# Other routing batches, the last routing ahead of the weight splits, and W_out's pieces side by side

## Chip, cores and metric

One NeuronCore of one Trainium2 chip runs the whole program. The metric is the device time in microseconds (us) of one execution; lower is better. A profiled execution comes with it. In the profile PE is TensorE (matmuls), PEld its weight loads, DVE is VectorE, ACT is ScalarE, POOL is GpSimd and SP is SyncE; a name with a q (SPq, POOLq) is the queue on which that engine issues DMAs.

## What is computed

Three stages follow each other, all in float32. First chunked local attention with eight memory keys, then a top-1 mixture of experts, then a dense layer with an ELU-like function between two matrices:

```python
# attention: 4 batches x 8 heads x 768 tokens, head_dim 64; chunks of 32, 16 to the left, 8 to the right, 8 memory keys
scores = scale * q_c @ k_full.T ;  a = exp(scores - max) / (sum + 1e-9) ;  out = a @ v_full
# mixture of experts: N = 3072 tokens, D = 512, E = 8, F = 1024
logits = x @ w_gate + modality_bias[modality_id]
e_idx = argmax(logits) ;  gate_w = softmax(logits)[e_idx]
out[mask] = gate_w[mask, None] * (maximum(x[mask] @ w1[e], 0.0) @ w2[e])      # for each expert e
# dense: d_ff = 2048
h = x @ w_in ;  g = where(h > 0, h, exp(minimum(h, 0)) - 1) ;  return g @ w_out
```

## The kernel before

**Precision.** Every large matmul is done as three fast ones: each operand is split into a high part and the low part that is left over, and high x high, high x low and low x high are added up in PSUM. A weight piece of 128 x 2048 is split by a conversion and a subtraction. For the first expert ScalarE (`high_w`, L834) and VectorE (`low_w`, L1087) split; for the later experts and for W_in and W_out GpSimd does both (L463 and L465, L486 and L488, L500 and L502).

**Attention** runs over 24 tiles of 128 tokens. SyncE loads q, k (L337) and v (L343) of a tile into one of three buffers. TensorE does for tile s: scores of s + 1 (L536), transposes of the probabilities (L546), transposes of x of tile s - 1 (L555), the gate logits of tile s - 2 (L567) and the outputs (L579). VectorE divides by the sum of the exponents (`divide`, L998) and writes x into one of 12 slots of a row buffer; for tile 12 and later it waits until the slot's old row block has been scattered.

**Routing** is done in four batches of six tiles. VectorE takes the logits, chooses an expert per token (`take_logits`, `choose`, L1007 to L1021), ScalarE takes the exponents (`weigh`, L828), VectorE tags each row with its gate weight and its token (`tag`), TensorE counts ranks (`ranks_in`, L589 and L590), VectorE makes of them each token's row in a DRAM tensor xs that is sorted by expert (`take_ranks`, `place`, L1035 to L1043). GpSimd then scatters the batch to xs, one indirect DMA per tile (L426). These steps lag: the batch of tiles 12 to 17 is chosen at tile 19 and placed at tile 20. After tile 21 TensorE counts the tokens per expert (`count`, L595), and VectorE picks the fullest expert as the first one (`pick_first`, L1051 to L1059). SyncE loads its W1 in two pieces (L349), waits for the scatters of 18 tiles, and loads the rows of its first two items (L354). GpSimd loads its W2 (L443) and then scatters the last six tiles, which are routed behind the loop over the tiles.

**Experts.** An item is a block of 128 rows of one expert; there are 26 here. For an item TensorE transposes the rows (`turn_rows`, L623), does layer 1 in two halves of 512 columns (`layer1`, L639 to L641), transposes h (`turn_h`, L648) and does layer 2 (L655 to L657), the latter for the item before. ScalarE converts (`high_x` L838, `high_h` L846), applies ReLU (L842) and stores a finished item to ys (`store`, L853); VectorE makes the low parts (`low_x` L1092, `low_h` L1098), copies the two tag columns (L1094), multiplies by the gate weight (`take_y`, L1109) and copies the token's number (L1110). Between its splits VectorE builds the tables of items (L1127 to L1198) from the counts. SyncE first writes eight blocks of padding behind the experts' rows (L370), then loads the rows of item 2 and on (L360). Items 0 to 2 are written out ahead of a loop over the rest. Each engine works through its own list in the order in which it is written, and waits on semaphores.

**From the experts to the dense layer.** W holds two sets of expert weights of 16384 columns each; W_in takes the lower half of it, W_out the upper one, where the last expert's weights lie here: W1 high, W1 low, W2 high, W2 low, 4096 columns each. W_out's high half lies ahead of its low half, so its first piece already covers W1 and W2. GpSimd therefore splits W_out only after the last layer 2 (L495). ScalarE copies the last item's h to a fixed place (L915), TensorE transposes the first rows of ys (L731) and that h (L738), VectorE casts the row numbers (L1223).

**Dense.** Six groups of 512 tokens. For each of 16 blocks f of 128 hidden columns TensorE does `up` (12 matmuls, L759 to L761), ScalarE and VectorE the function (L928, L930; L1253, L1256, L1258, L1260), and TensorE `down` of block f - 2 (12 matmuls, L767 to L769). `down` waits for the split of its W_out piece; piece m holds blocks 4m to 4m + 3. VectorE copies finished rows (L1244), GpSimd scatters them to the output (L510). At the very end the matmuls of blocks 14 and 15 of the last group stand behind one wait for both.

## Time and profile before

| | |
|---|---|
| time, median of 3 runs | 1060.23 us (1059.72 to 1061.53) |
| profiled execution | 1058.07 us, span 1056.3 us, granted clock 0.978 |
| PE busy | 988.2 us (94%) |
| DVE busy | 466.1 us (44%) |
| ACT busy | 259.3 us (25%) |
| POOL busy | 175.5 us (17%) |
| DMA | 88.26 MB |

The span is what the profiler records from the first to the last instruction; the profiled execution's own time is 1.8 us longer. A busy share is a mean over all stages: attention fills the first 124 us, the items run to 491 us, the dense layer to the end. The granted clock is TensorE's: 1.0 is its full level of 2.4 GHz, 0.5 the lower one of 1.2 GHz.

### The profile page before, as it was taken

The page shows a single profiled execution, that of the slowest core. Times are in us where ns is not written, and L with a number is a line of the kernel's source. Part 1 is how long each engine was busy: PE and PEld are TensorE (multiplying, and loading weights), DVE is VectorE, ACT ScalarE, POOL GpSimd, SP SyncE. Part 2 cuts the span into 40 slices and gives each one's busy share as a digit, 9 for nine tenths or more (in the row PEclk, how much of TensorE's full clock was granted, in tenths as well). Part 3 has the DMA queues.
Part 4 walks back from the last instruction along what each step waited for, and adds up shares of the span by engine and source line. Part 5 has one row for each costly group of instructions (what it writes and reads, how often), then busy time and mean ns, then how long its engine had stood idle before and what let it go on. Part 6 is the DMA issues. An engine that isn't in the chain of part 4 may idle for free.

```text
span 1056.3 us, 16496 instructions
## 1 busy us (share of the span) xinstructions
PE 988.2 (94%) x5904; PEld 809.6 (77%) x5905; DVE 466.1 (44%) x844; ACT 259.3 (25%) x405; POOL 175.5 (17%) x122
## 2 busy tenths in 40 slices
PE   5988677999999999996899999999999999999995
PEld 4877555788888888885688888888888888888884
DVE  5765564422222322224754545454454545445442
ACT  2433331222222222222122223222222222222220
POOL 3022225600064640003700100010010001001001
PEclk9999878999999999999999999999999999999998
DMA  7999837411143341111201101010110101001001
GB/s 258 334 339 322 295 102 218 163 49 40 40 129 120 98 141 40 42 68 52 88 1 40 40 1 41 1 40 1 41 40 0 40 0 40 0 0 40 1 1 40
DMA packets 29773, 88.26 MB, mean 84 GB/s; under 512 B 4512, under 2 KB 4512, under 8 KB 29728
## 3 DMA queue, kind: packets, MB, share of 16 engines
q1 hardware_dynamic: 16432, 49.27, 14.0%
q0 software_dynamic: 8736, 31.49, 8.7%
q10 hardware_dynamic: 4560, 6.88, 1.7%
q8 instruction: 31, 0.51, 0.2%
q14 instruction: 14, 0.11, 0.0%
HBM read 66.08 MB, written 21.54 MB: 83 GB/s over the span
## 4 chain that ended last, share of the span: by engine, by line
PE 83%; DMA 6%; DVE 5%; SPq 2%; issue 2%; ACT 2%; POOL 1%; ACTq 0%; DVEq 0%; POOLq 0%
PE duo L759 8%; PE duo L760 8%; PE duo L761 8%; PE duo L639 4%; PE duo L640 4%; PE duo L641 4%; PE solo L655 4%; PE solo L657 4%; PE solo L656 4%; PE solo L767 4%; PE duo L769 4%; PE duo L767 4%; PE duo L768 4%; PE solo L769 4%; PE solo L768 4%; DMA W_plain<-in_qk 3%
## 5 line engine op out<-in xcount | busy, mean ns | idle before, releaser
L759 PE MATMUL duo<-mem_r,W 128*128 128x512 f32 x384 | 154.4, 402 | 6.3 <-DVE mem L1258 6.3
L760 PE MATMUL duo<-mem_r,W 128*128 128x512 f32 x384 | 152.3, 397 | 0.0
L761 PE MATMUL duo<-mem_r,W 128*128 128x512 f32 x384 | 151.6, 395 | 0.0
L928 ACT ACTIVATE mem<-mem 128x512 f32<-128x512 f32 x96 | 60.7, 632 | 292.6 <-DVE mem L1253 292.6
L1253 DVE TENSOR_SCALAR mem<-duo 128x512 f32<-128x512 f32 x96 | 66.4, 691 | 132.2 <-PE duo L761 131.5
L510 POOL DMA_INDIRECT out<-staging,mem x24 | 23.4, 974 | 503.6 <-DVE staging L1244 499.0
L1260 DVE TENSOR_TENSOR mem_r<-mem,mem_r 128x512 fp32r<-128x512 f32 x96 | 69.0, 719 | 66.9 <-ACT mem_r L930 66.9
L639 PE MATMUL duo<-W,mem_r 128*128 (+1 forms) x208 | 86.9, 418 | 5.9 <-DVE mem_r L1092 3.5
L930 ACT ACTIVATE mem_r<-mem 128x512 fp32r<-128x512 f32 x96 | 60.6, 632 | 127.9 <-DVE mem L1258 127.9
L759 PEld LDWEIGHTS duo<-mem_r,W 128*128 128x128 f32 x384 | 72.7, 189 | 24.1 <-issue 7.9
L842 ACT ACTIVATE mem<-duo 128x512 f32<-128x512 f32 x52 | 31.1, 598 | 234.2 <-PE duo L641 234.2
L655 PE MATMUL solo<-W,mem_r 128*128 (+1 forms) x208 | 84.9, 408 | 3.6 <-issue 3.6
L761 PEld LDWEIGHTS duo<-mem_r,W 128*128 128x128 f32 x384 | 72.5, 189 | 17.5
L760 PEld LDWEIGHTS duo<-mem_r,W 128*128 128x128 f32 x384 | 72.9, 190 | 15.6
L640 PE MATMUL duo<-W,mem_r 128*128 (+1 forms) x208 | 84.3, 405 | 0.0
L641 PE MATMUL duo<-W,mem_r 128*128 (+1 forms) x208 | 84.3, 405 | 0.0
L657 PE MATMUL solo<-W,mem_r 128*128 (+1 forms) x208 | 82.7, 398 | 0.0
L656 PE MATMUL solo<-W,mem_r 128*128 (+1 forms) x208 | 82.6, 397 | 0.0
L1256 DVE TENSOR_SCALAR mem<-mem 128x512 f32<-128x512 f32 x96 | 51.9, 540 | 67.0 <-ACT mem L928 67.0
L767 PE MATMUL duo<-W,mem_r 128*128 128x512 f32 x192 | 75.5, 393 | 1.3 <-DVE mem_r L1260 1.3
L767 PE MATMUL solo<-W,mem_r 128*128 128x512 f32 x192 | 76.4, 398 | 0.0
L769 PE MATMUL duo<-W,mem_r 128*128 128x512 f32 x192 | 75.7, 394 | 0.0
(185 smaller groups left out, 1559.9 us busy)
## 6 DMA issues: line engine op xcount, KB each, us to landing
W_plain<-in_qk SPq DMA_DIRECT2D x48, 384.0 KB, 5.5
W_plain<-in_v SPq DMA_DIRECT2D x48, 260.0 KB, 4.9
staging<-in_moe_w POOLq DMA_DIRECT2D x8, 1024.0 KB, 6.9
mem<-xs SPq DMA_DIRECT2D x27, 257.0 KB, 2.7
ys<-mem ACTq DMA_DIRECT2D x26, 256.5 KB, 3.7
mem<-ys SPq DMA_DIRECT2D x6, 1026.0 KB, 5.4
staging<-in_moe_w_in POOLq DMA_DIRECT2D x4, 1024.0 KB, 6.5
staging<-in_moe_w_out POOLq DMA_DIRECT2D x4, 1024.0 KB, 6.3
```

What stands on the lines that cost most here:

```text
L639: nc.tensor.matmul(psH[:, n, :], xh[j][:, kk, :], w_high, start=(kk == 0), stop=False)
L640: nc.tensor.matmul(psH[:, n, :], xh[j][:, kk, :], w_low, start=False, stop=False)
L641: done = nc.tensor.matmul(psH[:, n, :], xl[j][:, kk, :], w_high, start=False, stop=(kk == KD - 1))
L655: nc.tensor.matmul(psY[j][:, :], hh[:, kk, :], w_high, start=(kk == 0), stop=False)
L656: nc.tensor.matmul(psY[j][:, :], hh[:, kk, :], w_low, start=False, stop=False)
L657: done = nc.tensor.matmul(psY[j][:, :], hl[:, kk, :], w_high, start=False, stop=(kk == KF - 1))
L759: nc.tensor.matmul(psA[f % 2], w_in_at(0, kk, f), gxh[j][:, kk, :], start=(kk == 0), stop=False)
L760: nc.tensor.matmul(psA[f % 2], w_in_at(0, kk, f), gxl[j][:, kk, :], start=False, stop=False)
L761: done = nc.tensor.matmul(psA[f % 2], w_in_at(1, kk, f), gxh[j][:, kk, :], start=False, stop=(kk == KD - 1))
L767: nc.tensor.matmul(psR[t], gh[f % 4][:, rows_t], w_out_at(0, f), start=(f == 0), stop=False)
L768: nc.tensor.matmul(psR[t], gh[f % 4][:, rows_t], w_out_at(1, f), start=False, stop=False)
L769: return nc.tensor.matmul(psR[t], gl[f % 4][:, rows_t], w_out_at(0, f), start=False, stop=(f == KF2 - 1))
```

## The change

- Routing goes by batches of 8, 8, 4 and 4 tiles. Batches are placed at tiles 10, 18 and 22, the last one behind the loop. The first expert is picked after tile 19, from the first 16 tiles. The row buffer keeps 12 slots.
- SyncE waits for the scatters of 16 tiles before it loads the first rows; the loads of the first W2 move from GpSimd's queue to SyncE's, behind these rows.
- The first rows are turned into another PSUM bank, ahead of the gate of tile 23. ScalarE converts them before it splits weights. VectorE does the last routing ahead of its first weight split, and the tables ahead of the splits of W2 and of `low_h(0)`. TensorE does item 0's layer 1 with the high weights of both pieces first, then with the low ones.
- The two small copies of an item (tags, token number) move from VectorE to ScalarE.
- ScalarE stores an item at the start of the next item but one, as before in order, but the store of the last but one item comes behind the copy of the last h and two conversions.
- W_out's pieces have high and low side by side; the first two are split after the last layer 1, the others after the last layer 2.
- At the end, block 14's matmuls stand ahead of the wait for block 15.

The diff, cut to its core:

```diff
-ROUTE_STEPS = 14
-LOGIT_LAG = TPB + 1
-RANK_LAG = TPB + 2
-FIRST_AT = 2 * TPB + RANK_LAG + 1
-X_BUFS = 2 * TPB
+ROUTES = ((0, 8), (8, 8), (16, 4), (20, 4))
+FIRST_ROUTE = 1
+X_BUFS = 12
+LOGITS_AT, RANKS_AT = ({at + n - 1 + lag: b for b, (at, n) in enumerate(ROUTES)} for lag in (2, 3))
+FIRST_AT = sum(ROUTES[FIRST_ROUTE]) + 3
...
-            at = 2 * PART + PART * low + D * f
+            at = 2 * PART + PIECE * (2 * (f // PER) + low) + D * (f % PER)
...
-            for n in range(X_BUFS):
-                sp.wait_ge(scattered[n], 16 * (2 if n < TPB else 1))
+            for g in range(sum(ROUTES[FIRST_ROUTE])):
+                sp.wait_ge(scattered[g % X_BUFS], 16 * (g // X_BUFS + 1))
             first = sp.value_load(first_row[0:1, 0:1], min_val=0, max_val=XS_ROWS - REGION)
             for i in range(FIRST_ITEMS):
                 sp.dma_start(rows[i], xs[bass.ds(first + P * i, P), :]).then_inc(rows_loaded[i], 16)
+            for n in range(PIECES):
+                sp.dma_start(*w2_piece(w2, first_raw(PIECES + n), e, n)).then_inc(first_staged[PIECES + n], 16)
...
-            wait_alone(pool, layer2_done, items + 1, pool_seen)
+            wait_alone(pool, h_done, items * 2 + 1, pool_seen)
             for m in range(LAST_PIECES):
-                at = 2 * PART + PIECE * m
-                high, low = W[:, at:at + PIECE], W[:, at + PART:at + PART + PIECE]
+                if m == LAST_PIECES // 2:
+                    wait_alone(pool, layer2_done, items + 1, pool_seen)
+                at = 2 * PART + 2 * PIECE * m
+                high, low = W[:, at:at + PIECE], W[:, at + PIECE:at + 2 * PIECE]
...
             turn_rows(0, 0, 0)
+            gate(N_TILES - 1)
             pe.wait_ge(xh_ready, 1)
             pe.wait_ge(xl_ready, 1)
-            layer1(0, RANK, 0, by_piece=True)
-            ranks_in(BATCH - 1)
-            layer1(0, RANK, 1)
+            pe.wait_ge(split_high, 1)
+            layer1_first(0, 0)
+            ranks_in(N_ROUTES - 1)
+            pe.wait_ge(split_high, 2)
+            layer1_first(1, 0)
+            pe.wait_ge(split_done, 1)
+            layer1_first(0, 1)
+            count(N_ROUTES - 1)
+            pe.wait_ge(split_done, 2)
+            layer1_first(1, 1, last=True)
             turn_rows(1, 1, 0)
-            count(BATCH - 1)
...
+            down(n, KF2 - 2)
             pe.wait_ge(gh_ready, KF2 * (n + 1))
             pe.wait_ge(gl_ready, KF2 * (n + 1))
             for t in range(GROUP):
-                down_rows(n, KF2 - 2, t)
                 down_rows(n, KF2 - 1, t).then_inc(row_done, 1)
...
+            high_x(0, 0)
             high_w(0)
-            high_x(0, 0)
+            weigh(N_ROUTES - 1)
             high_w(1)
-            weigh(BATCH - 1)
             relu(0, 0, 0)
...
             def item(i, j):
+                store(i - 2)
                 relu(i, j, 0)
                 high_h(i - 1)
                 relu(i, j, 1)
                 high_x(i + 1, 1 - j)
-                store(i - 1)
...
+            act.wait_ge(h_ready, items * 2)
             nc.scalar.activation(h[0], last_h, ACT.Copy).then_inc(h_moved, 1)
             high_gx(0, 0, 0)
             high_gx(0, 0, 1)
+            store(items - 2)
             high_h(items - 1)
...
+            low_x(0, 0)
+            take_logits(N_ROUTES - 1)
+            choose(N_ROUTES - 1)
+            tag(N_ROUTES - 1)
             low_w(0)
-            low_x(0, 0)
+            take_ranks(N_ROUTES - 1)
+            place(N_ROUTES - 1)
             low_w(1)
-            take_logits(BATCH - 1)
-            choose(BATCH - 1)
-            tag(BATCH - 1)
-            low_w(2)
-            take_ranks(BATCH - 1)
-            place(BATCH - 1)
-            low_x(1, 1)
-            low_w(3)
...
+            low_x(1, 1)
...
+            low_w(2)
+            low_w(3)
+            low_h(0)
```

## Rows read from the trace of the kernel before

**Rows 1.** The page's second part, granted TensorE clock in 40 slices:
```profile
PEclk9999878999999999999999999999999999999998
```

**Rows 2.** Timeline of PE: start us, us, engine, line, tiles, count, idle time before:
```profile
122.38 1.91 PE L567 MATMUL solo<-mem 128*128 128x8 f32 x16
134.04 1.09 PE L623 MATMUL solo<-mem 128*128 128x128 f32 x4 [9.75 <-DMA mem<-xs]
...
156.51 0.40 PE L655 MATMUL solo<-W,mem_r 128*128 128x512 f32 x1
...
174.66 0.63 PE L623 MATMUL solo<-mem 128*128 128x128 f32 x4 [1.73 <-DMA mem<-xs]
...
186.62 0.49 PE L639 MATMUL duo<-W,mem_r 128*128 x1 [1.81 <-DVE mem_r L1092]
```

**Rows 3.** The chain that ended last, 84 to 134 us: start us, us, what:
```profile
84.44 10.27 DMA W_plain<-in_qk
...
117.55 8.92 DMA xs<-mem
...
127.51 6.39 DMA mem<-xs
```

**Rows 4.** Timeline of POOL, first scatters of the third and fourth batch:
```profile
111.22 0.96 POOL L426 DMA_INDIRECT xs<-mem  x1 [22.87 <-DVE mem L1043]
...
147.87 1.03 POOL L426 DMA_INDIRECT xs<-mem  x1 [27.76 <-DVE mem L1043]
```

**Rows 5.** Timeline of DVE: dividing tiles 18 and 23, a low half, low x:
```profile
100.80 0.69 DVE L998 TENSOR_TENSOR mem<-duo,mem 128x512 f32<-128x512 f32 x1
...
121.14 0.69 DVE L998 TENSOR_TENSOR mem<-duo,mem 128x512 f32<-128x512 f32 x1
...
137.66 2.29 DVE L1087 TENSOR_TENSOR W<-W_plain,W 128x2048 fp32r<-128x2048 f32 x1 [1.10 <-ACT W L834]
...
147.62 0.69 DVE L1092 TENSOR_TENSOR mem_r<-solo,mem_r 128x512 fp32r<-128x512 f32 x1
```

**Rows 6.** Timeline of SP: issue of the first W1 and of the padding:
```profile
116.28 2.25 SPq L349 DMA_DIRECT2D W_plain<-in_moe_w  x2
...
151.57 9.79 SPq L370 DMA_DIRECT2D xs<-mem  x8
```

**Rows 7.** Timeline of PE, from the last item to the dense layer:
```profile
481.17 1.97 PE L738 MATMUL duo<-mem 128*128 128x128 f32 x8 [4.83 <-ACT mem L915]
...
485.83 0.49 PE L655 MATMUL solo<-W,mem_r 128*128 x1 [1.17 <-issue]
...
499.59 0.46 PE L759 MATMUL duo<-mem_r,W 128*128 128x512 f32 x1 [2.25 <-DVE mem L1258]
...
507.60 0.47 PE L759 MATMUL duo<-mem_r,W 128*128 128x512 f32 x1 [2.16 <-DVE mem L1258]
```

**Rows 8.** Timeline of ACT, the copy of the last h:
```profile
480.06 1.06 ACT L915 ACTIVATE mem<-mem 128x1024 f32 x1 [9.48 <-issue]
```

**Rows 9.** Timeline of POOL, first and last operation of W_out's split, eight in all:
```profile
491.88 1.89 POOL L500 TENSOR_SCALAR W<-staging 128x2048 fp32r<-128x2048 f32 x1 [110.16 <-PE solo L657]
...
516.60 4.92 POOL L502 TENSOR_TENSOR W<-staging,W 128x2048 fp32r<-128x2048 f32 x1
```

**Rows 10.** Busy time in a stretch: PE, PEld, DVE, ACT, POOL, clock, DMA share, GB/s:
```profile
491.00:522.00 31.00, 25.42 (x99) 19.22 (x97) 22.93 (x17) 4.43 (x7) 28.57 (x10) 0.94 0.31 110
```

**Rows 11.** Timeline of ACT, the high half of a weight piece:
```profile
135.66 1.90 ACT L834 ACTIVATE W<-W_plain 128x2048 fp32r<-128x2048 f32 x1
```

**Rows 12.** Two lines' instructions: duration in ns, least, median, most; first and last start:
```profile
L1256 DVE TENSOR_SCALAR mem<-mem x96: 426/428/3257, 495.9 to 1037.5; 128x512 f32<-128x512 f32 x96
...
L1094 DVE COPY mem<-mem x27: 157/160/3245, 136.4 to 471.2; 128x2 f32 x23, 128x2 f32<-128x2 f32 x4
```

**Rows 13.** Timeline of POOL, first and last of the last four stores:
```profile
1043.45 0.96 POOL L510 DMA_INDIRECT out<-staging,mem  x1 [74.64 <-DVE staging L1244]
...
1047.57 0.96 POOL L510 DMA_INDIRECT out<-staging,mem  x1 [0.44 <-issue]
```

More of the change, by code:

```diff
@@ L371, in _ @@
             sp.wait_ge(pads_written, 16 * E)
-            for n in range(TPB, X_BUFS):
+            for n in range(X_BUFS):
                 sp.wait_ge(scattered[n], 32)
@@ L587, in ranks_in @@
                     pe.wait_ge(slots_ready, b)
-                rk = rk_ps.rearrange("p (e t) -> p e t", e=E)
-                nc.tensor.matmul(rk, before, chosen[:, :, 1:TPB + 1], start=True, stop=False)
-                nc.tensor.matmul(rk, ones, earlier[:, :, 0:TPB], start=False, stop=True).then_inc(ranked, 1)
+                nc.tensor.matmul(rk_ps, before, chosen[:, :, 1:R_MAX + 1], start=True, stop=False)
+                nc.tensor.matmul(rk_ps, ones, earlier[:, :, 0:R_MAX], start=False, stop=True).then_inc(ranked, 1)
             def count(b):
@@ L901, in _ @@
             high_x(3, 1)
-            store(1)
             with act.Fori(1, N_ITEMS // 2 + 1) as m:
@@ L1023, in tag @@
             def tag(b):
-                of_x = slice(b % 2 * TPB, b % 2 * TPB + TPB)
-                c.link(nc.vector.tensor_copy(x[:, of_x, D + 1], token[:, b * TPB:b * TPB + TPB]))
+                at, n = ROUTES[b]
+                cut = min(at + n, (at // X_BUFS + 1) * X_BUFS)
+                runs = [(first, end) for first, end in ((at, cut), (cut, at + n)) if first < end]
+                for first, end in runs:
+                    c.link(nc.vector.tensor_copy(x[:, first % X_BUFS:(end - 1) % X_BUFS + 1, D + 1], token[:, first:end]))
```

155 lines of the change are left out of this document (86 added, 69 removed).

## The prediction

> **What bounds the kernel now.** I read the busy shares by slice first, then the timelines of the two places where they drop, then the chain of waits to see who is late there. In the slices of the page the TensorE clock stands at its full level except in the first fifth, in the slice around 480 and in the last one [rows 1]. Between 200 and 470 us, and from 525 to 1035 us, TensorE is without a gap; what is done there can't be shortened by this change, since it takes no matmul away. So only three stretches matter: the end of attention up to the fourth item of the expert loop (121 to 187 us), the passage from the last item to the dense layer with its first groups (476 to 522 us), and the tail.
>
> In the first stretch TensorE ends the gates of the last tiles at 124.3 and stands until 134.04, waiting for the first expert's rows [rows 2]. The chain says why [rows 3]: the last row scatter of the third routing is issued at 117.55 and lands 8.92 us later, and the load of the rows behind it takes 6.39 us, because 4 MB of first-expert weights go through the DMA engines then. The third routing's scatters begin at 111.22 [rows 4], the first weights are issued at 116.28 [rows 6]. Behind it TensorE waits again for the third item's rows until 174.66, and the fourth item starts at 186.62 [rows 2].
>
> In the second stretch TensorE is idle for 4.83 us before 481.17, waiting for the copy of the last item's h [rows 7]; ScalarE makes that copy only at 480.06, as it first waits at the store of the item before [rows 8]. The last second layer runs from 485.83 to 491.5 [rows 7]. Only then does GpSimd split W_out, from 491.88 to 521.52 [rows 9], and beside it TensorE has 25.42 us of work in 31.0 us at a granted clock of 0.94 [rows 10].
>
> **The change, part by part.**
>
> *Routing by 8, 8, 4, 4 and the first choice from 16 tiles.* Before, the batch that must be in DRAM before the first rows are loaded is placed after tile 20 and is six scatters; afterwards it is placed after tile 18 and is eight. Tile 18 is divided at 100.80 [rows 5]. GpSimd needs 0.96 us for a scatter plus 0.30 of issue, so the eight take 10.1 us where six took 7.6.
> When tile 18 comes is a matter of DMA. The loads of attention alone nearly fill the DMA engines (1.29 MB per tile of about 3.8 us), so every scatter (0.26 MB) inside that stream is paid: around each of the first two batches a load of q and k takes 8.5 to 10.3 us to land, where 5.5 is the median (the longer one in [rows 3]), and I count 11 us of standstill for 12 scatters, 0.9 each. Up to tile 18 only eight scatters are now ahead, four fewer: 3 to 4 us gained there; given back partly, as eight more come while the loads of the last four tiles run (0 to 3 us; three tiles are prefetched). The change also adds a wait: a slot of the row buffer is free for tiles 12 and 20 only when the scatter of tiles 0 and 8 has landed, two tiles after its routing instead of four. The scatter needs 7 to 9 us to land, two tiles take 7.6, so VectorE is held there by 1 to 3 us, and the scores of the next tile are queued behind. For tile 12 I count nothing, since the stream of loads holds it anyway; for tile 20 I take 2. Tile 18 then is divided near 97, tile 23 near 119.3 instead of 121.14 [rows 5] (bounds 117.5 and 122.5).
> The eight scatters run from about 98.6 to 108.5, the last lands 7 to 10 us after its issue, at 119 by the longer value, as the weights now go out beside it near 108 instead of 116.28. SyncE needs 1 us behind that to issue the rows. Their own load had W2 beside it, on GpSimd's queue; now W2 is behind the rows on SyncE's queue, so 3 to 6.4 us [rows 3]; I take 4.5. The first rows are in at 124.5 instead of 134.04: 9.5 us (bounds 6.5 and 10.7; attention's own end, at 121.5, is not far behind as the next bound).
>
> *The last routing ahead of the splits.* Call T the start of turning the first rows (134.04 before, 124.5 after). Nothing of this moves the scatters of the first items; it moves the order of VectorE, ScalarE and TensorE behind T. ScalarE converts x first, then splits the first weight piece, 1.9 us [rows 11]; VectorE does low x, fourteen small links of routing (some 3 us), two low halves of 2.29 us each [rows 5], interleaved with them. The last scatters get their places at T+8.5 instead of T+13.5. But TensorE's first item now ends with the matmuls on the low weights, which need both low halves: layer 1 of item 0 is done at T+12, as against T+11.3. ScalarE's high half of W2's first piece comes behind its relu and ahead of the second rows, so low x of item 1 ends at T+15.7 instead of 148.3, that is T+14.3 [rows 5]. Then VectorE has 3 us of tables and both low halves of W2 (4.6 us) before low h of item 0, which ends at T+24.3; TensorE starts layer 2 of item 0 at T+24.7 instead of 156.51, T+22.5 [rows 2]. Loss: 2.2 us.
> From there TensorE is the bound in both: 16.4 us to the end of item 1's layer 2. Before, it then stood 1.73 us for the third item's rows [rows 2]; these hang on eight writes of padding, 9.79 us of issuing from 151.57 [rows 6] and two DMAs of some 6 us behind them. Now the writes start at T+11 instead of T+17.5, and the rows are there at T+34, 7 us before they are needed. So turning the third rows goes from T+40.6 to T+41.2, a net loss of 0.6, and the stretch gains 9.5 − 0.6 = 8.9 us. What hides the W2 load behind the rows is TensorE's first item: it is needed at T+12 and lands some 8 us after T.
>
> *The store taken out of the end of an item, the tags copied by ScalarE.* Inside the loop the order stays the same, one item's store before the next item's relu, and each item is 12.5 us of TensorE without a gap; the copies (0.2 us each on ScalarE, which waits some 8 us an item) cost nothing. At the last item the copy of h no longer stands behind the store: ScalarE has it done by 474.5. Next late is VectorE: its take of y ends at 476.6, the loop's exit costs it 1.4 us, then ids, two low halves and low h end at 480.7. Layer 2 starts at 481.1 instead of 485.83 [rows 7]: 4.7 us.
>
> *W_out side by side, half split under the last item.* W_out's first two pieces now cover only the last expert's W1, free at 469.6; GpSimd splits them from 470 to 484.4, the third from 487.2, and is done at 500.8, 14 us after layer 2 instead of 30 [rows 9]. TensorE doesn't wait for W_out itself but for VectorE: a step of 0.43 us takes up to 3.26 when GpSimd works [rows 12], and it sets both gaps of 2.25 and 2.16 us [rows 7], besides two smaller ones and a stretch at the clock's lower level (1.2 GHz; its matmuls 0.43 us apart instead of 0.23). The third and fourth piece still lie under the first two groups, so a gap of 2.5 and one of 1.5 stay, and the other 4.6 of 8.6 us go, 3.2 if the clock falls again. I take 4.2. The same shared work now lies beside the last item: there VectorE's operations have an operand in PSUM, but for the cast of the ids. A copy of two columns from SBUF took 3245 ns instead of 157 beside GpSimd [rows 12].
> The Trainium skill (GPSIMD Engine Reference, Specifications) speaks against this edit: GpSimd shares its SBUF interfaces with VectorE, with contention for VectorE's instructions in a 2-port mode or with two SBUF inputs; by that rule the cast could be held too, and the sum would be 1.5 us smaller if it meets a conversion, up to 4.6 if it meets a subtraction.
>
> *The tail.* TensorE uses its last wait for the matmuls of the step before and ends 1.3 us earlier, but the first row block is complete a little later than now, and then GpSimd's four stores, 1043.45 to 1047.57 [rows 13], at their own least spacing of 1.3 us, end where they did. Nothing, within 0.3 us.
>
> Sum: 8.9 + 4.7 + 4.2 = 17.8 us. The profiled execution took 1058.07 us (span 1056.3); it would be 1040.3. The other runs lie about 2.2 above it (median 1060.23), so the forecast is 1042.4 us; 1039 to 1046 with the bounds above.
>
> **The rivals.**
> *Attention pays for the bigger batches.* Both waits on a slot (tiles 12 and 20) add to the loads' standstill, and eight scatters beside weights and the last loads land late: attention ends 3 us later, the first rows come at 129. For it: DMA is full in these slices. Against: a held tile lets loads catch up. First stretch 4 instead of 8.9: 1047.3.
> *The cast of the ids waits for GpSimd* as the two-column copy does, until one of its operations (1.9 or some 4.6 us long [rows 9]) ends; layer 2 starts 3 us later: 1045.4. Against: a one-column copy beside GpSimd took 0.14 us, and the cast's elements lie apart.
> *More than the sum.* With fewer gaps the clock doesn't fall in the four episodes between 148 and 191 us, which cost about 1.5 us each; three saved: 1037.9.
> *It doesn't do what it says.* Eight scatters end where six did, so the first rows come at 132 or later, and GpSimd's work only moves: with 2.5 + 0 − 0.6 and the gaps refilled, within 2 us of 1060.2.
> *Slower.* Behind T everything is now chained to the first rows: the last gate follows their transposes on TensorE, the logits follow low x on VectorE, the exponent follows the first split on ScalarE, then padding and all later rows. Each us that T is late counts in full, where before the splits and the routing went on meanwhile. It decides from T = 142, and at T = 145 the time is 1063. The last scatter would have to land after 138; those of now land 7 to 9 us after issue.
>
> **How the numbers follow.** Forecast 1042.4: 0.60. Attention pays: 0.16. Cast: 0.08. More than the sum: 0.11. No effect: 0.02. Slower: 0.03. The range takes in the first three cases and part of the fourth, 1038 to 1048.5. A difference of 0.2% (2.1 us) is about what a measurement of this kernel can tell from none: faster 0.95, same 0.02, slower 0.03.
>
> **What would show it.** Tile 23 divided near 119 and tile 20 held for its slot; the first rows turned near 124.5 and TensorE's gap before them 2 to 3 us; layer 2 of item 0 at T+24.7; no wait on a DMA before the third rows; the first layer 2 after the loop 4.7 us earlier against the loop's end; two gaps of VectorE's making after it, not four; the last four stores 1.3 us apart. It is wrong if the first rows come after 128, if the cast takes over 1 us, or if the loop's items are not 12.5 us.

## The result and the profile after

The changed kernel took 1046.24 us (median of 4 runs, 1042.85 to 1048.13) where the kernel before took 1060.88 on the same chip: ratio 0.986, 95% interval 0.983 to 0.989. Run again on another chip it took 1042.89 (1038.58 to 1049.42) against 1064.21: 0.979 (0.975 to 0.984). The gain is 14.6 us by the first comparison and 21.3 by the second, and single runs spread over some 11 us, which will matter below.

The profiled execution after took 1046.88 us with a span of 1045.1 us, that is 11.2 less than the 1056.3 of before. Its chain of waits near the end of attention, only the two pieces that matter:

```profile
106.03 1.42 SPq L343
107.49 9.23 DMA W_plain<-in_qk
```

The late one is no longer the last row scatter and the rows behind it [rows 3]; it is the load of q and k for tile 23, the last one. The timeline of TensorE (start, length, engine, line, and in brackets the idle time before and who ended it), from there to the fourth item:

```profile
116.77 1.94 PE L539 MATMUL duo<-W_plain 128*32 128x128 f32 x32 [4.04 <-DMA W_plain<-in_qk]
118.64 1.12 PE L549 MATMUL solo<-mem 128*128 128x128 f32 x4
...
122.99 1.96 PE L582 MATMUL duo<-W_plain,mem 128*32 128x130 f32 x32
126.30 0.66 PE L558 MATMUL solo<-mem 128*128 128x128 f32 x4 [0.49 <-DVE mem L1023]
...
130.09 0.66 PE L558 MATMUL solo<-mem 128*128 128x128 f32 x4 [1.32 <-DVE mem L1023]
...
131.40 0.63 PE L623 MATMUL solo<-mem 128*128 128x128 f32 x4
...
156.29 0.47 PE L667 MATMUL solo<-W,mem_r 128*128 128x512 f32 x1 [0.15 <-issue]
...
172.61 0.60 PE L623 MATMUL solo<-mem 128*128 128x128 f32 x4
...
183.08 0.49 PE L651 MATMUL duo<-W,mem_r 128*128 x1 [1.91 <-DVE mem_r L1126]
```

The first rows are turned at 131.40 (134.04 in [rows 2]), and TensorE has no gap before them: attention itself ends just there. The scores at 116.77 are those of tile 23 (TensorE makes them ahead of the outputs of tile 22), and they take 1.94 us. The windows (length, then the busy time of PE, PEld, DVE, ACT and POOL with counts, the granted clock, the DMA share, GB/s) say why:

```profile
95.00:105.00 10.00, 8.65 (x166) 7.60 (x164) 8.35 (x30) 3.59 (x7) 1.51 (x2) 1.00 0.86 307
105.00:115.00 10.00, 7.74 (x160) 6.81 (x160) 7.67 (x28) 3.73 (x7) 6.16 (x7) 1.00 1.00 357
115.00:125.00 10.00, 8.23 (x85) 7.13 (x86) 2.67 (x9) 2.01 (x4) 0.00 (x0) 0.51 0.97 341
```

While the eight scatters run (the POOL column) the DMA engines are full; TensorE stands 4.04 us, and then it is busy 82% of the next 10 us at half the clock. VectorE's divisions (L1023) of tiles 18, 20, 22 and 23, with the later one's slot wait, and SyncE's queue:

```profile
101.36 0.69 DVE L1023 TENSOR_TENSOR mem<-duo,mem 128x512 f32<-128x512 f32 x1
...
109.52 0.69 DVE L1023 TENSOR_TENSOR mem<-duo,mem 128x512 f32<-128x512 f32 x1 [0.22 <-DMA xs<-mem]
...
125.55 0.69 DVE L1023 TENSOR_TENSOR mem<-duo,mem 128x512 f32<-128x512 f32 x1
129.35 0.69 DVE L1023 TENSOR_TENSOR mem<-duo,mem 128x512 f32<-128x512 f32 x1
```

```profile
112.76 1.02 SPq L355 DMA_DIRECT2D W_plain<-in_moe_w  x2
122.08 0.89 SPq L360 DMA_DIRECT2D mem<-xs  x2
123.07 1.75 SPq L362 DMA_DIRECT2D W_plain<-in_moe_w  x2
```

The rows are issued at 122.08, so they wait for TensorE and not TensorE for them.

The passage to the dense layer: TensorE, then ScalarE, VectorE and GpSimd.

```profile
471.77 1.04 PE L750 MATMUL solo<-mem 128*128 128x128 f32 x8
...
478.46 0.79 PE L667 MATMUL solo<-W,mem_r 128*128 x1 [0.27 <-issue]
...
485.05 0.39 PE L778 MATMUL duo<-mem_r,W 128*128 128x512 f32 x1
...
493.14 0.47 PE L778 MATMUL duo<-mem_r,W 128*128 128x512 f32 x1 [2.24 <-DVE mem L1290]
```

```profile
468.87 1.06 ACT L939 ACTIVATE mem<-mem 128x1024 f32 x1 [1.76 <-issue]
```

```profile
472.25 0.75 DVE L1142 TENSOR_SCALAR mem<-solo,mem 128x512 f32<-128x512 f32 x1 [4.51 <-PE solo L669]
474.33 1.44 DVE L1255 CAST mem<-mem 128x4 int32<-128x4 f32 x1 [1.33 <-issue]
```

```profile
466.11 1.90 POOL L503 TENSOR_SCALAR W<-staging 128x2048 fp32r<-128x2048 f32 x1 [87.95 <-PE duo L653]
468.10 4.63 POOL L505 TENSOR_TENSOR W<-staging,W 128x2048 fp32r<-128x2048 f32 x1
...
473.82 1.92 POOL L503 TENSOR_SCALAR W<-staging 128x2048 fp32r<-128x2048 f32 x1
475.82 4.55 POOL L505 TENSOR_TENSOR W<-staging,W 128x2048 fp32r<-128x2048 f32 x1
...
485.43 1.90 POOL L503 TENSOR_SCALAR W<-staging 128x2048 fp32r<-128x2048 f32 x1 [3.96 <-PE solo L669]
...
494.11 4.89 POOL L505 TENSOR_TENSOR W<-staging,W 128x2048 fp32r<-128x2048 f32 x1
```

The copy of h (L939) is done at 469.9, before the loop's last take of y. W_out is ready at 499.0, 13.95 us after the last layer 2 instead of 30, and one gap of 2.24 us is left of four. But the cast of the ids takes 1.44 us, and it ends at 475.77, with GpSimd's conversion (475.74).

The two profiles side by side, as the stretches add up to the span:

| stretch | before | after | gain |
|---|---|---|---|
| start to first rows turned (T) | 134.04 | 131.40 | 2.64 |
| T to the fourth item | 52.58 | 51.68 | 0.90 |
| fourth item to the first transpose of the dense layer | 288.69 | 288.69 | 0 |
| from there to the last layer 2 | 10.52 | 6.69 | 3.83 |
| last layer 2 | 5.67 | 6.59 | -0.92 |
| from its end to the last low half of the dense layer | 547.87 | 543.10 | 4.77 |
| from there to the end | 16.93 | 16.95 | 0 |

The last low half counts from its start (1028.15 after). 8.6 us come from the stretches behind T, and in the changed kernel these repeat: in its second profile they are 51.84, 288.70, 6.69, 6.43 and 543.08. T doesn't repeat. So the experiments ask two things: what sets T, and whether each of the later edits has the gain that this table gives it.

### The profile page after: what moved, and what is told of

Same layout as the page of the kernel before. It is cut to its first block, busy times and chain, and to the rows that moved or that the text cites. A ratio compares the mean times of both kernels' runs of the same rounds, so it can differ in the third digit from the quotient of the medians.

```text
span 1045.1 us, 16479 instructions
## 1 busy us (share of the span) xinstructions
PE 989.7 (95%) x5904; PEld 812.7 (78%) x5905; DVE 447.4 (43%) x794; ACT 267.1 (26%) x458; POOL 173.7 (17%) x120
## 4 chain that ended last, share of the span: by engine, by line
PE 89%; DMA 4%; DVE 2%; ACT 1%; issue 1%; SPq 1%; POOL 0%; DVEq 0%; POOLq 0%; ACTq 0%
PE duo L779 9%; PE duo L778 9%; PE duo L780 8%; PE solo L667 5%; PE solo L668 5%; PE solo L669 5%; PE duo L651 5%; PE duo L653 5%; PE duo L652 5%; PE solo L786 4%; PE duo L788 4%; PE solo L788 4%; PE solo L787 4%; PE duo L787 4%; PE duo L786 4%; DMA W_plain<-in_qk 4%
## 5 line engine op out<-in xcount | busy, mean ns | idle before, releaser
L1285 DVE TENSOR_SCALAR mem<-duo 128x512 f32<-128x512 f32 x96 | 66.3, 691 | 135.6 <-PE duo L780 135.2
L1292 DVE TENSOR_TENSOR mem_r<-mem,mem_r 128x512 fp32r<-128x512 f32 x96 | 66.6, 694 | 67.0 <-ACT mem_r L955 67.0
L651 PE MATMUL duo<-W,mem_r 128*128 (+1 forms) x200 | 82.1, 411 | 7.0 <-DVE mem_r L1126 7.0
L653 PE MATMUL duo<-W,mem_r 128*128 (+1 forms) x200 | 80.2, 401 | 0.0
L652 PE MATMUL duo<-W,mem_r 128*128 (+1 forms) x200 | 80.0, 400 | 0.0
L786 PE MATMUL solo<-W,mem_r 128*128 128x512 f32 x192 | 76.4, 398 | 0.0
L788 PE MATMUL duo<-W,mem_r 128*128 128x512 f32 x192 | 75.7, 394 | 0.0
L788 PE MATMUL solo<-W,mem_r 128*128 128x512 f32 x192 | 75.5, 393 | 0.0
L787 PE MATMUL duo<-W,mem_r 128*128 128x512 f32 x192 | 75.4, 393 | 0.0
L786 PE MATMUL duo<-W,mem_r 128*128 128x512 f32 x192 | 75.4, 393 | 0.0
```

What stands on the lines that cost most here:

```text
L651: nc.tensor.matmul(psH[:, n, :], xh[j][:, kk, :], w_high, start=(kk == 0), stop=False)
L652: nc.tensor.matmul(psH[:, n, :], xh[j][:, kk, :], w_low, start=False, stop=False)
L653: done = nc.tensor.matmul(psH[:, n, :], xl[j][:, kk, :], w_high, start=False, stop=(kk == KD - 1))
L786: nc.tensor.matmul(psR[t], gh[f % 4][:, rows_t], w_out_at(0, f), start=(f == 0), stop=False)
L787: nc.tensor.matmul(psR[t], gh[f % 4][:, rows_t], w_out_at(1, f), start=False, stop=False)
L788: return nc.tensor.matmul(psR[t], gl[f % 4][:, rows_t], w_out_at(0, f), start=False, stop=(f == KF2 - 1))
```

## The experiments

In each profile I read T, the time from the division of tile 18 to that of tile 23 (5 tiles), TensorE's waits for q and k within it, and its lowest granted clock in steps of 5 us from 105 to 130. "Beside" is how many scatters go out after tile 18 and before the last loads; in the kernels with eight the last one or two go out just behind these. The last column is the median where there were four runs, else the one time.

| kernel | beside | tile 18 | 18 to 23 | waits for q, k | lowest clock | T | us |
|---|---|---|---|---|---|---|---|
| before | 0 | 100.80 | 20.3 | 0 | | 134.04 | 1058.07 |
| r5_before | 0 | 102.30 | 21.5 | 0 | | 136.33 | 1056.93 |
| after | 8 | 101.36 | 28.0 | 4.04 | 0.50 | 131.40 | 1046.24 |
| r1_after | 8 | 99.84 | 30.9 | 3.91 | 0.50 | 133.94 | 1042.89 |
| r6_wout_late | 8 | 98.12 | 27.0 | 2.10 | 0.50 | 127.20 | 1047.56 |
| r7_store_first | 8 | 99.83 | 30.5 | 4.06 | 0.50 | 133.56 | 1051.31 |
| r8_ids | 8 | 96.12 | 22.8 | 2.13 | 0.62 | 120.94 | 1032.88 |
| r10_ids | 8 | 98.85 | 26.2 | 2.76 | 0.74 | 127.14 | 1041.45 |
| r12_tail | 8 | 103.43 | 26.6 | 2.54 | 0.50 | 133.22 | 1047.49 |
| r9_paced | 4, 1, 3 | 95.37 | 28.4 | 2.02 | 0.50 | 127.01 | 1041.58 |
| r3_6648 | 4 | 102.49 | 24.1 | 2.90 | 0.66 | 128.66 | 1047.55 |
| r4_hold | 4 | 101.01 | 24.6 | 1.92 | 0.50 | 128.79 | 1043.31 |
| r11_hold_ids | 4 | 96.65 | 24.2 | 2.10 | 0.50 | 124.02 | 1042.47 |
| r2_six | 0 | 104.43 | 20.8 | 0 | | 134.08 | 1045.64 |

**The changed kernel again** (r1_after), no edit.

> The changed kernel once more, to see how much its attention stage varies. Both theories: 1044 to 1048 us; tile 23 divided between 126 and 131 us, one wait of some 4 us for q and k in the last four tiles, first rows turned between 129 and 133 us.

Measured: 1042.89 us, ratio 0.979 (0.975 to 0.984). Behind T everything repeats within 0.2 us. T is 133.94, 9.4 later than I had forecast and 2.5 later than in the first profile, with the same signature: a wait of 3.91 us for tile 23's q and k (the expectations call it tile 22's), then a clock of 0.50 to 130 us. Its four runs took 1049.42 (profiled, clock over the span 0.972), 1044.67 (0.975), 1038.58 (0.981) and 1041.11 (0.985). The profiled one is the slowest here, so one profile of this kernel says little about T. The median lies 1.1 us below the range that I expected, T 0.9 us above it.

**Batches of six** (r2_six): all the other parts of the change stay.

```diff
-ROUTES = ((0, 8), (8, 8), (16, 4), (20, 4))
-FIRST_ROUTE = 1
-ROUTE_STEPS = (14, 16, 15, 14)
+ROUTES = ((0, 6), (6, 6), (12, 6), (18, 6))
+FIRST_ROUTE = 2
+ROUTE_STEPS = (14, 14, 14, 14)
```

> The changed kernel with the routing batches of before (four of six tiles, first expert from 18). Theory A, the eight scatters beside the loads of the last tiles starve attention: tile 23 is divided near 121.5 again, the rows of 18 tiles come later in exchange, near 131, so the time stays at 1046 us. Theory B, one of the other edits (order of TensorE behind the loop, the loads on SyncE's queue) delays the end of attention: tile 23 stays near 129 and the time rises to 1050 or more, as rows and attention are both late.

Measured: 1045.64 us (1044.40 to 1050.03), ratio 0.983 (0.979 to 0.986). On that chip r1_after had 1042.89, and the intervals overlap. My theory A (tile 23 near 121.5, rows near 131) had both marks too early by 3 to 4 us, and its time, 1046, was met. The rows bind again, as in the kernel before, while attention ends undisturbed at the full clock. TensorE, then the windows:

```profile
134.08 1.11 PE L623 MATMUL solo<-mem 128*128 128x128 f32 x4 [6.62 <-DMA mem<-xs]
```

```profile
105.00:115.00 10.00, 9.68 (x187) 8.55 (x179) 7.69 (x27) 3.99 (x8) 0.00 (x0) 1.00 0.90 285
115.00:125.00 10.00, 8.89 (x170) 7.87 (x169) 6.41 (x22) 4.19 (x8) 5.76 (x6) 1.00 0.66 206
125.00:135.00 10.00, 2.37 (x17) 2.29 (x18) 0.90 (x2) 0.60 (x1) 0.00 (x0) 0.69 0.82 266
```

The rows are issued at 131.15, 2.9 us before they are turned: with W2 behind them their load is short (6.39 in [rows 3]). So bigger batches exchange 6.6 us of waiting for rows against a wait for q and k and a lower clock. What they gain can't be told from none by these medians (2.75 us between them).

**Batches of 6, 6, 4, 8** (r3_6648), the first expert still chosen from 16 tiles and the rows still waiting for 16 scatters, but only four of these run beside the last loads.

```diff
-ROUTES = ((0, 8), (8, 8), (16, 4), (20, 4))
-FIRST_ROUTE = 1
-ROUTE_STEPS = (14, 16, 15, 14)
+ROUTES = ((0, 6), (6, 6), (12, 4), (16, 8))
+FIRST_ROUTE = 2
+ROUTE_STEPS = (14, 14, 15, 14)
```

> The changed kernel with batches of 6, 6, 4 and 8: the same 16 tiles are placed at tile 18, but only four scatters are left to do then. Theory A: no load of q and k in the last four tiles takes 9 us, tile 23 is divided near 122, the first rows are turned near 125, and the time is 1040 us. Rival: what starves attention is any scatter or the earlier first weights beside the last loads; then tile 23 is divided after 127 and the time stays within 2 us of 1046.

Measured: 1047.55 us (1044.78 to 1050.07), ratio 0.986 (0.982 to 0.990). T is 128.66. The step from tile 18 to 23 lies between the others: 24.1 us with four scatters beside it, 20.3 to 21.5 with none, 22.8 to 30.9 (mean 27.4) in the seven profiles with eight. The first rows at 125 and the 1040 us of my theory A didn't come; the time is the rival's.

**The second batch's last four scatters held** (r4_hold) until the scores of tile 22, the last but one, are made: the same scatters, but four of them go out behind the issue of the last loads (from 110.31, where these are issued by 109.94).

```diff
                 for g in range(at, at + n):
+                    if g == X_BUFS:
+                        pool.wait_ge(scored, N_TILES - 1)
```

> The changed kernel with the scatters of tiles 12 to 15 held until the scores of tile 22 are done; those of tiles 8 to 11 go as before. Theory A, bytes of scatters in the stream of loads: the wait before tile 22's scores shrinks from 4 us to under 1.5, tile 23 is divided near 122, the first rows come near 129 as their scatters end later, 1044 us. Rival, the stall has nothing to do with these bytes: tile 23 still near 129, rows later still, 1049 us.

Measured: 1043.31 us (1042.72 to 1044.44), ratio 0.981 (0.978 to 0.985). Tile 18 to 23 takes 24.6 us, and T is 128.79, although four scatters go out later than in the changed kernel. With r3_6648 this shows that attention's end sets T and not the last scatter, and it goes with the view that scatters inside the stream of loads stretch it: four fewer than in the changed kernel, with the first weights as early, and the stretch is some 3 us shorter than the mean with eight. One profile with eight (r8_ids, 22.8) is shorter still. The step from four scatters to none (r2_six) also moves the first weights, from 112.76 in the changed kernel to 120.39, and what they cost beside the last loads was not varied alone. In the time it is the same as r1_after on that chip (1042.89).

**The kernel before once more** (r5_before), a single run, no edit.

> The kernel before once more, for its trace. If all the spread between executions comes from the loads of attention, the stretch from the turning of the first rows to the last store is that of the first trace within 0.5 us (913.5 us), and the first rows are turned anywhere between 133 and 143 us. Rival: the spread is in the dense layer or the items; then that stretch differs by over 1 us.

Measured: 1056.93 us, span 1055.2. T is 136.33, the fourth item 49.09 us behind it instead of 52.58. So the kernel before has a spread too, of 2.3 us in T and of 3.5 behind it, and the 0.9 gained there in my table is less than that. The rival of my expectation holds: from the first rows to the last store it is 910.1 us, 3.4 less than in the first profile. TensorE has no wait for the third rows here and turns them at T+38.7, not T+40.6. Counted against this profile the change gains 4.9 us in T and 5.2 behind it, where my table has 2.6 and 8.6.

**W_out split late again** (r6_wout_late): side by side as in the change, but all four pieces behind the last layer 2.

```diff
-            wait_alone(pool, h_done, items * 2 + 1, pool_seen)
+            wait_alone(pool, layer2_done, items + 1, pool_seen)
             for m in range(LAST_PIECES):
-                if m == LAST_PIECES // 2:
-                    wait_alone(pool, layer2_done, items + 1, pool_seen)
```

> The changed kernel, but all of W_out is split only after the last layer 2, as before. Theory: two gaps and a stretch of low clock come back in the first groups, so that from the end of the last layer 2 to the last step of the function it takes 547.9 us again instead of 543.1; but with GpSimd idle the cast of the ids takes 0.16 us instead of 1.44, and the last layer 2 starts 5.3 us after the first rows of the dense layer are turned instead of 6.7 and runs at full clock (5.7 us instead of 6.5). So 2.5 us longer from those rows on. Rival: the cast was long for another reason, and the split costs the full 4.8.

Measured: 1047.56 us in a single run. The gaps of before are back (TensorE):

```profile
489.12 0.47 PE L776 MATMUL duo<-mem_r,W 128*128 128x512 f32 x1 [2.23 <-DVE mem L1288]
497.13 0.47 PE L776 MATMUL duo<-mem_r,W 128*128 128x512 f32 x1 [2.15 <-DVE mem L1288]
505.15 0.47 PE L776 MATMUL duo<-mem_r,W 128*128 128x512 f32 x1 [0.66 <-DVE mem L1288]
512.21 0.47 PE L776 MATMUL duo<-mem_r,W 128*128 128x512 f32 x1 [1.20 <-DVE mem L1288]
```

From the end of the last layer 2 to the last low half it is 547.80 us again (543.10 in the changed kernel, 547.87 before). So the early split is worth 4.7 us there, and what it costs is seen on VectorE: without GpSimd beside it the same cast takes 0.17 us and layer 2 starts 5.66 us behind the first transpose instead of 6.69.

```profile
470.77 0.17 DVE L1253 CAST mem<-mem 128x4 int32<-128x4 f32 x1 [1.33 <-issue]
```

Its last layer 2 took 7.17 us (6.59 after, 5.67 before), so the lower clock there is not the cast's doing alone. From the first transpose to the last low half it is 4.3 us longer than in the changed kernel, where I had expected 2.5.

**The store ahead of the copy of h** (r7_store_first).

```diff
             act.wait_ge(h_ready, items * 2)
+            store(items - 2)
             nc.scalar.activation(h[0], last_h, ACT.Copy).then_inc(h_moved, 1)
...
             high_gx(0, 0, 1)
-            store(items - 2)
```

> The changed kernel with the store of the last but one item ahead of the copy of the last h again. Theory: ScalarE waits for VectorE's product at this store, the copy comes some 5 us later, and the last layer 2 starts 9 to 10.5 us after the first rows of the dense layer are turned instead of 6.7. Rival: ScalarE's loop exit is what made the copy late; then 7 us or less.

Measured: 1051.31 us in a single run, T 133.56. ScalarE's copy comes at 477.05, 3.0 us behind the first transpose (2.9 ahead of it in the changed kernel), and layer 2 starts at +7.93 instead of +6.69:

```profile
475.48 0.20 ACT L873 ACTIVATE mem<-mem 128x1 f32 x1 [6.08 <-DVE mem L1142]
476.49 0.35 ACTq L876 DMA_DIRECT2D ys<-mem  x1
477.05 1.06 ACT L940 ACTIVATE mem<-mem 128x1024 f32 x1 [1.36 <-issue]
```

That lies between my theory (9 us or more) and its rival (7 or less). Moving the store alone is worth 1.2 us. The kernel before needs +10.52, so 2.6 of the 3.8 us come from the rest of the rewritten exit (the copies of an item on ScalarE, the order of VectorE); which of these it is I didn't separate.

**The ids cast column by column** (r8_ids, a single run; r10_ids, the same kernel in four runs).

```diff
-                nc.vector.tensor_copy(ids[j], gx[:, :, D]).then_inc(ids_ready, 1)
+                for t in range(GROUP):
+                    done = nc.vector.tensor_copy(ids[j][:, t:t + 1], gx[:, t, D:D + 1])
+                done.then_inc(ids_ready, 1)
```

> The changed kernel with the cast of the four ids done as four casts of one column. Theory, VectorE is held only for instructions that can take both of its SBUF ports, and one column can't: four times 0.14 us, none held beside GpSimd, the last layer 2 starts 5.6 us after the first rows of the dense layer are turned instead of 6.7, and its clock does not fall, 5.7 us instead of 6.5. Rival, any copy from SBUF is held beside GpSimd: still 6.7 us or more.

> The kernel after with the cast of the ids as four one-column copies, timed now in rounds. Theory A: the cast is worth 1.1 us by itself and the rest of what the single look of it showed (1032.88 us, first rows at 120.94) was the spread of the attention stage from run to run: median 1040 to 1044, first rows anywhere from 121 to 134. Theory B (the cast changes the placing of something early): the first rows come below 124 again and the time is 1033 to 1036.

Measured: 1032.88 us in the single run, but 1041.45 (1039.00 to 1048.50) in the four, ratio 0.984 (0.979 to 0.990). The local effect is there in both, in spite of GpSimd's conversion beside it, which runs from 467.77 to 469.69 (r10_ids, VectorE; then TensorE):

```profile
468.29 0.34 DVE L1256 CAST mem<-mem 128x1 int32<-128x1 f32 x4 [1.33 <-issue]
```

```profile
471.38 0.50 PE L667 MATMUL solo<-W,mem_r 128*128 x1 [0.79 <-DVE mem_r L1131]
```

Layer 2 starts at +5.65 us instead of +6.69, and it lasts 5.70 instead of 6.59 (5.69 in r8_ids, 5.68 and 5.69 in r9_paced and r11_hold_ids, which have this edit too): 1.9 us in all, in four profiles of four; without the edit the layer lasts 6.4 to 7.5 in all profiles behind the change. The profiled executions of this one kernel took 1032.88 and 1039.00 us, 6.1 apart, and their T is 120.94 and 127.14, 6.2 apart: all but some 2 us of the single run's gain was attention's and not the edit's. Against the kernel before it is faster; from the changed kernel (1046.24, 1042.89) its median can't be told apart.

**Scatters spread** (r9_paced): meant as one scatter per tile in the stream of loads, with the cast by columns.

```diff
                 for g in range(at, at + n):
+                    if 0 < g < 16:
+                        pool.wait_ge(scored, min(g + 11, N_TILES))
```

> The kernel after with GpSimd's scatter of each tile of the first two batches held until the scores of eleven tiles later are made (tile 1 behind the scores of tile 12, tile 13 and later ones behind those of the last tile), so that the scatters stand one by one in the stream of loads instead of eight in a row, and with the ids cast in four one-column copies. Theory A (eight scatters in a row starve TensorE of q and k for some 4 us, and its clock then stands at its lower level while it works off the next tiles; this, not the number of the scatters, is what the last six tiles cost): no wait of TensorE for q and k above 2.5 us between tiles 18 and 24, tile 18 to tile 23 divided within 23 us (28.0 and 30.9 in the two profiles of the changed kernel), the last tile divided near 121, the first rows turned at 123 to 126, time 1036 to 1040. Theory B (each scatter has its price of 1 us wherever it stands, since the DMA engines are full): the last tile is divided at 125 to 130 as before the edit, the first rows come at 129 to 134, time 1042 to 1046.

Measured: 1041.58 us (1039.22 to 1045.05), ratio 0.983 (0.979 to 0.987), T 127.01. The edit did only part of what it was meant to do. The second batch is placed so late that its first four scatters still stand in a row (GpSimd):

```profile
97.19 0.96 POOL L436 DMA_INDIRECT xs<-mem  x1 [13.99 <-DVE mem L1078]
...
100.99 0.96 POOL L436 DMA_INDIRECT xs<-mem  x1 [0.30 <-issue]
104.31 0.96 POOL L436 DMA_INDIRECT xs<-mem  x1 [2.37 <-PE duo L541]
111.39 0.96 POOL L436 DMA_INDIRECT xs<-mem  x1 [6.12 <-PE duo L541]
```

One more follows by itself, and the last three come behind the last wait for q and k. So this run doesn't tell a spread batch from one in a row. Theory A missed on its main number all the same: tile 18 to 23 took 28.4 us, not 23. The wait for q and k was short, 2.02 us at 109.85, and the clock was at its lower level from then on:

```profile
105.00:115.00 10.00, 7.62 (x95) 6.96 (x96) 5.11 (x20) 2.87 (x6) 3.15 (x4) 0.78 1.03 391
115.00:125.00 10.00, 8.38 (x85) 6.74 (x85) 4.04 (x13) 1.90 (x3) 3.84 (x4) 0.50 0.58 171
```

From 115 on DMA has room (0.58) and TensorE waits for no load, yet the last two tiles are divided 5.85 us apart (117.94 and 123.79), where two tiles at the full clock are 3.78 apart (104.61 and 108.39). A tile at the lower clock costs 2.1 us more. Theory B (each scatter costs 1 us wherever it stands) gave T and the time too late by 2 us or less, with its premise, eight scatters in the stream, not met either. Tile 18 was early (95.37), which no run here puts down to the edit, and the time is that of r10_ids.

**Four scatters held, with the cast by columns** (r11_hold_ids): the edits of r4_hold and r8_ids together (held, as there, until tile 22's scores, not the last tile's).

> Only the last four of the second batch's eight scatters held until the last tile's scores are made (as in the kernel with four of them held), with the ids in four one-column copies. Theory A (the batch in a row is the cost; half of it is spared): tile 18 to tile 23 divided in some 24.5 us, first rows at 127 to 130, time 1040 to 1043, between the evenly spread kernel and the unheld one. Theory B (each scatter costs the same wherever it stands): the same time as the unheld one within 1 us.

Measured: 1042.47 us (1036.14 to 1044.05), ratio 0.984 (0.980 to 0.988). Tile 18 to 23 took 24.2 us, as expected of four scatters; T was 124.02, earlier than expected because tile 18 came at 96.65 already. Up to its last wait for q and k this run is like r9_paced: four scatters in a row from 98.48, waits of 2.10 us in all, the last one ending there:

```profile
110.20 1.08 PE L541 MATMUL duo<-W_plain 128*32 128x128 f32 x32 [1.84 <-DMA W_plain<-in_qk]
```

But its clock stays full until 115 (0.56 from 110 to 115 in r9_paced), and its stretch is 4.2 us shorter. So the moment at which the clock falls after such a wait is worth as much as four scatters (4.2 us here, 3.4 there), and no run here shows what decides that. In its time this run is level with r9_paced and r10_ids (1041.6 and 1041.5).

**The old tail** (r12_tail): block 14's matmuls behind the wait for block 15 again.

```diff
-            down(n, KF2 - 2)
             pe.wait_ge(gh_ready, KF2 * (n + 1))
             pe.wait_ge(gl_ready, KF2 * (n + 1))
             for t in range(GROUP):
+                down_rows(n, KF2 - 2, t)
                 down_rows(n, KF2 - 1, t).then_inc(row_done, 1)
```

> The kernel after with the old order of the last matmuls: TensorE doesn't use its last wait for the step before. My step (the tail brings nothing, as GpSimd's four stores at 1.3 us spacing end last in both): from the last low half of the gated product to the last store issued 8.2 us instead of 8.4, and the end of the kernel counted from there is the same within 0.3 us. Rival (the new order is worth the 1.3 us by which TensorE ends earlier): the end counted from the last low half is over 1 us later with the old order.

Measured: from the last low half to the last store 8.20 us, to the end of the span 16.8 us; in the changed kernel 8.38 and 16.95. TensorE ends 1.6 us later with the old order and nothing else does. The stores of the changed kernel (GpSimd) show why:

```profile
1032.73 0.96 POOL L513 DMA_INDIRECT out<-staging,mem  x1 [75.15 <-DVE staging L1276]
1033.99 0.96 POOL L513 DMA_INDIRECT out<-staging,mem  x1 [0.30 <-DVE staging L1276]
1035.26 0.96 POOL L513 DMA_INDIRECT out<-staging,mem  x1 [0.30 <-issue]
1036.53 0.96 POOL L513 DMA_INDIRECT out<-staging,mem  x1 [0.30 <-issue]
```

They are 1.27 apart, their least spacing. The first comes 4.58 us behind the last low half, in the old order 4.08, where they then stand 1.37 apart.

## Why the prediction was right or wrong

The time, 1046.24, lies in my range, 3.8 us above the forecast of 1042.4. It is past the bounds of the forecast's own sum (1039 to 1046) and in the range because that takes in two rivals. Two of the three signs that I had named for being wrong came, first rows after 128 (131.40) and a cast of over 1 us (1.44), and the gap of 2 to 3 us ahead of the first rows, a sign of being right, didn't. By its steps:

**The first rows at 124.5: wrong.** This is the step that failed, and it is the term "given back partly, as eight more come while the loads of the last four tiles run (0 to 3 us; three tiles are prefetched)". I had tile 18 at 97 and tile 23 at 119.3. The seven profiles whose eight scatters are not held have tile 18 at 96.1 to 103.4, in the mean 99.6, and tile 23 on average 27.4 us behind it, against 20.9 in the two of the kernel before: 6.5 us where I took 2. Those 2 were for the wait on tile 20's slot, so the term itself stood in my sum at nothing, though my own price of 0.9 us a scatter makes 7.2 of eight. In the first profile three tiles of prefetch don't cover it, because tile 23's q and k are issued at 106.0, in the middle of the eight scatters (most of them lie between 105 and 115), and land only at 116.7. r2_six, r3_6648 and r4_hold put it down to the scatters: 20.8, 24.1 and 24.6 us with none, four and four; how much of the step from none to four belongs to the earlier first weights stays open. And I had priced only the standstill. In every profile with scatters in that stretch (11 of 11) TensorE waits 1.9 to 4.1 us for q and k there and its granted clock falls (to 0.50 to 0.74 in the lowest 5 us); in the three without there is no such wait, and the clock stays at 0.96 or more in each 5 us from 105 to 125. At 2.1 us a tile the last two tiles alone can lose 4.2 of the 6.5 us by it.

The 3 to 4 us up to tile 18 were about 2 in the mean (101.6 before, 99.6 after). Against that the rows were better than forecast. I had T 5.2 us behind tile 23, with the rows as the bound; it was 2.05 (3.22 at the lower clock, as in r1_after), since late attention gave scatters and rows all the time they need. The waits on a row slot, 2 us at tile 20 and nothing at tile 12 in my sum, were 0.22 and 0.95 in the first profile, and at most 1.6 in any. Together T came in the mean of these seven at 129.6, which is 5.6 us ahead of the kernel before (135.2 in two profiles) and not 9.5; between the two first profiles it was 2.6.

So of my rivals "attention pays for the bigger batches" was the nearer one: first rows at 129, 1047.3 us. Its price was right and half of its reason: the scatters beside the last loads, not the waits on a slot. I had argued against it that a held tile lets loads catch up; no run shows that alone, and what the loads cost was paid in a wait for q and k and in the clock behind it.

**Behind T: right in its marks, not in its gain.** Layer 2 of item 0 at T+24.9 (T+24.7 forecast), the third rows at T+41.2 (T+41.2), and no wait on a DMA before them. The fourth item followed at T+51.7 instead of T+52.6 in the first profile of before, with three episodes of the lower clock between 148 and 191 us instead of four; the other profile of before had three as well, no wait for the third rows, and T+49.1. So the 0.9 may be chance, and the 1.73 us of that wait, which my sum took as given, was not there in each execution. The padding and the later rows bind nothing any more, as expected.

**The copy of h: 4.7 forecast, 3.8 found.** The copy came off the path as forecast, though r7_store_first gives the store's place only 1.2 us of it and the other 2.6 are not separated. One term was missing, the one that I had put among the rivals with 8 in 100: the cast of the ids waits for GpSimd. It cost 1.0 us of start. With the cast by columns the start is at +5.65, which is 4.87 us earlier than before, my 4.7. My argument against the rival, that a one-column copy beside GpSimd took 0.14 us, holds for one column: four such casts take 0.34 us together, but the one cast of four columns took 1.44. The Trainium skill (GPSIMD Engine Reference, Specifications) has VectorE contend for the SBUF interfaces that it shares with GpSimd in a 2-port mode; by that rule the forecast was to be 1.5 us smaller if the cast meets a conversion, and the trace agrees: it met one, and took 1.27 us longer. That the single columns escape this is what r10_ids shows.

**The last layer 2**: nothing forecast, 0.9 us lost to a lower clock (5.67 to 6.59 us), gone again in all four profiles with the cast by columns.

**W_out: 4.2 forecast, 4.8 found**, and 4.7 by r6_wout_late. Of the two gaps that I left standing (2.5 and 1.5) the first measured 2.24, the second wasn't there in the two profiles of the changed kernel; in r4_hold, r7_store_first and r12_tail it came with 1.18 to 1.20. With the cast's 1.0 us and the slower layer 2 counted against it, the early split still pays.

**The tail: nothing forecast, nothing found** (r12_tail: 0.2 us in favour of the old order).

The sum was 17.8 us. For the profiled execution it was 11.2: T 2.6 instead of 9.5, all the rest 8.6 instead of 8.3 (5.2 against the second profile of before, so that the match to 8.3 is partly luck). By the medians it was 14.6. That the medians lie further apart than the profiles fits the spread of T, but no trace was taken of the unprofiled runs, so their T stays unknown.

What stays open is the spread itself. The kernel with the cast by columns turned its first rows at 120.94 and at 127.14, the changed kernel at 131.40 and at 133.94. The run of 1032.88 us (r8_ids) moved 370 GB/s between 60 and 80 us where the two profiles of the changed kernel moved 341 and 344; I found nothing in the program that explains it, and it decides more than any of the batch sizes that I tried.

## What to carry to other kernels

A load that is prefetched three steps ahead is not covered when a burst on another queue fills the DMA engines for two steps: ask where in the burst its issue falls. Price a standstill of TensorE not by its length alone, but with what the next tiles take at the lower clock. When work is moved beside GpSimd, look at every VectorE instruction there whose operands all lie in SBUF, small ones too; splitting such a copy into single columns can free it. And where one stage spreads by more than the effect, compare the stage's own marks in several profiles: a single run lay 8.6 us below the median of the same kernel. Before an edit's run is read, see in its trace whether the edit moved what it was to move: of eight scatters that were to be spread, four still stood in a row.

## What the runs showed of the hardware

- After a wait of 2 to 4 us for data, TensorE ran at the lower clock (0.50) for up to 20 us (r1_after, 115 to 135) while it was 84 to 89% busy. A wait of 2.13 us (r8_ids, clock full until 120) and one of 2.02 us (r9_paced, clock 0.50 from there to 130) had quite different sequels, so its length alone doesn't tell.
- A VectorE cast of 128x4 from SBUF to SBUF, started in a conversion of GpSimd, ended with it, within 0.03 us: 1.44 us against 0.17 alone. Four casts of 128x1 at the same place took 0.34 us together.
- Row scatters of 0.26 MB in a stream of loads that keeps DMA full stretched the stream by 0.8 to 0.9 us each in the mean, the loss at the lower clock and whatever the earlier first weights cost included: 3.4 us for four (r3_6648, r4_hold and r11_hold_ids, 24.3 against 20.9), 6.5 for eight (1.9 to 10.0 in single profiles).
- Over a whole run the granted clock goes with the time in the main: 0.986 at 1032.88 us, 0.971 at 1051.31; but in r1_after 0.985 at 1041.11 and 0.981 at 1038.58.
